# Strassen's seven products in the input projection of a float32 MLP

### What is the reference?

```python
def _moe_ref(x, w_a, w_b, w_out):          # 320 -> 1536 -> 320
    a = x @ w_a
    b = x @ w_b
    return (a * b @ w_out).astype(np.float32)

def _moe2_ref(x, w_in, w_out):             # 320 -> 2048 -> 320
    h = x @ w_in
    g = np.maximum(0.01 * h, h)
    return (g @ w_out).astype(np.float32)

def reference(**kwargs):
    ...
    attn_out = _attn_ref(**attn_kwargs)
    x = attn_out.transpose(0, 2, 1, 3).reshape(B * S, H * D)
    x = _moe_ref(x=x, **moe_kwargs)
    return _moe2_ref(x=x, **moe2_kwargs)
```

### What was edited?

The input projection of the second MLP is done for two tiles of hidden channels at a time (a pair), over two chunks and the two halves of the 320 input channels. Of each operand seven 128-column (weights) or 256-column (activations) blocks are built: four blocks and sums of them. GpSimd builds the sums and splits all seven into parts; a half has 160 channels, and the 32 beyond 128 stand with their rests in a third buffer, so that each product is four matmuls of 256 columns. The first MLP's result is no longer split as it leaves PSUM: it is copied to x1, and from there a DMA brings it into the buffers that GpSimd works on. Products 1 and 2, 5 and 3, and 6, 7 and 4 share a bank each; VectorE adds them, with copies of two partial results that ScalarE takes, into the two hidden tiles of the pair.

```diff
+NPAIR = NT2 // 2
+NM = 7
+A11, A12, S3, A22, S1, S2, S4 = range(NM)
+B11, T1, B21, B22, T3, T2, T4 = range(NM)
+PRODUCTS = {1: (A11, B11), 2: (A12, B21), 3: (S4, B22), 4: (A22, T4), 5: (S1, T1), 6: (S2, T2), 7: (S3, T3)}
...
         OT = 2
-        OUT = (5, 6, 7, 2)
+        OUT = (5, 2, 3, 4)
+        M1_BANK, M5_BANK, M6_BANK = 0, 6, (7, 1)
...
+        def h_bank(k):
+
+            n, x = divmod(k, 2)
+            return M6_BANK[n % 2] if x else M1_BANK
...
+            def load_ops(g):
+
+                groups = [n for n, (c, chunks) in enumerate(SPANS1) if c < 2 * (g + 1)]
+                sp.wait_ge(x1_copied, x1_copies(groups[-1] + 1))
+                sp.wait_ge(rest_added, groups[-1] + 1)
+                if g >= 2:
+                    sp.wait_ge(m_done[4], NPAIR * (g - 1))
...
-            for j in range(NT2):
-                load_w2(j)
+            load_w2(0)
+            load_ops(0)
+            load_ops(1)
+            for p in range(1, NPAIR):
+                load_w2(p)
+            load_ops(2)
...
+            def split(raw_buf, parts_buf, size, low_rows, in_sem, in_count, sums, split_sem, ready, count, pairs):
+
+
+                pool.wait_ge(in_sem, in_count)
+                for k, (out, x, y, op) in enumerate(pairs):
+
+                    if k:
+                        pool.wait_ge(sums, 2 * (len(pairs) * count + k))
+                    for part in range(2):
+                        a, b, c = (operand(raw_buf, size, part, n) for n in (out, x, y))
+                        nc.gpsimd.tensor_tensor(a, b, c, op).then_inc(sums, 1)
+                pool.wait_ge(sums, 2 * len(pairs) * (count + 1))
+                high, low, mixed = (operand(parts_buf, size, part, 0, NM) for part in range(3))
+                rest, whole = (operand(raw_buf, size, part, 0, NM) for part in range(2))
+                nc.gpsimd.tensor_scalar(mixed, rest, 1.0, 1.0, ALU.mult, ALU.mult).then_inc(split_sem, 1)
+                pool.wait_ge(split_sem, 3 * count + 1)
+                nc.gpsimd.tensor_tensor(mixed[low_rows], rest[low_rows], mixed[low_rows].bitcast(F32),
+                                        ALU.subtract).then_inc(split_sem, 1)
+                pool.wait_ge(split_sem, 3 * count + 2)
+                nc.gpsimd.tensor_scalar(high, whole, 1.0, 1.0, ALU.mult, ALU.mult).then_inc(split_sem, 1)
+                pool.wait_ge(split_sem, 3 * count + 3)
+                nc.gpsimd.tensor_tensor(low, whole, high.bitcast(F32), ALU.subtract).then_inc(ready, 1)
...
-            for j in range(NT2):
-                w2_split(j)
+            split_w2(0)
+            split_ops(0)
+            split_ops(1)
+            for p in range(1, NPAIR):
+                split_w2(p)
+            split_ops(2)
...
# ScalarE
+            for n in range(N2 * NPAIR):
+                copy_m1(n)
+                if n:
+                    hidden_high2(2 * n - 1)
+                copy_m5(n)
+                if n == 1:
+                    copy_x1(Tile(TILES1 - 1))
+                elif n > 1 and n % NPAIR == 1:
+                    copy_outputs(n // NPAIR - 1)
+                copy_hidden(2 * n)
+                hidden_high2(2 * n)
+                copy_hidden(2 * n + 1)
+            hidden_high2(2 * N2 * NPAIR - 1)
...
# VectorE
+            def first_sum(n):
+
+                dve.wait_ge(m1_copied, n + 1)
+                dve.wait_ge(m_done[6], n + 1)
+                if n:
+                    dve.wait_ge(c12_done, n)
+                nc.vector.tensor_tensor(m16[:], banks[:, M6_BANK[n % 2], 0:CT], m1_copy[:], ALU.add).then_inc(m16_done, 1)
+
+            def sum_c12(n):
+                dve.wait_ge(m16_done, n + 1)
+                dve.wait_ge(m_done[2], n + 1)
+                dve.wait_ge(m_done[3], n + 1)
+                nc.vector.tensor_tensor(banks[:, M1_BANK, CT:TG], banks[:, M5_BANK, 0:CT], m16[:],
+                                        ALU.add).then_inc(c12_done, 1)
...
+            for n in range(N2 * NPAIR):
+                if n:
+                    hidden_low2(2 * n - 1)
+                first_sum(n)
+                if n > 1 and n % NPAIR == 1:
+                    copy_outputs(n // NPAIR - 1)
+                sum_c12(n)
+                second_sum(n)
+                if n == 1:
+                    add_x1(Tile(TILES1 - 1))
+                gate2(2 * n)
+                hidden_low2(2 * n)
+                sum_c21(n)
+                sum_c22(n)
+                gate2(2 * n + 1)
+            hidden_low2(2 * N2 * NPAIR - 1)
             copy_outputs(N2 - 1)
...
# TensorE
+            def product(m, n):
+
+                g, p = divmod(n, NPAIR)
+                if m == 1:
+                    pe.wait_ge(ops_ready, g + 1)
+                    pe.wait_ge(w2_ready, p + 1)
+                    if n:
+                        pe.wait_ge(low2_done, 2 * n - 1)
+                    else:
+                        pe.wait_ge(copy_done, TILES1)
+                elif m == 6:
+                    if n >= 2:
+                        pe.wait_ge(low2_done, 2 * n - 2)
+                    elif n == 1:
+                        pe.wait_ge(low_done, TILES1)
+                elif m == 5:
+                    if n:
+                        pe.wait_ge(c22_done, n)
+                elif m == 2:
+                    pe.wait_ge(m1_copied, n + 1)
+                elif m == 3:
+                    pe.wait_ge(m5_copied, n + 1)
+                elif m == 7:
+                    pe.wait_ge(m16_done, n + 1)
+                else:
+                    pe.wait_ge(m167_done, n + 1)
+                bank = {1: M1_BANK, 2: M1_BANK, 3: M5_BANK, 5: M5_BANK}.get(m, M6_BANK[n % 2])
+                a, b = PRODUCTS[m]
+                first = m in (1, 5, 6)
+                for k, (pa, pb) in enumerate(((0, 0), (1, 0), (0, 1), (2, 2))):
+                    ins = nc.tensor.matmul(banks[:, bank, 0:CT], operand(pair_r[p], P, pa, a),
+                                           operand(ops_r[g % 2], CT, pb, b), start=(first and k == 0),
+                                           stop=(k == 3), skip_group_check=True)
+                ins.then_inc(m_done[m], 1)
...
-            for t in [Tile(n) for n in range(TILES)]:
+            for t in [Tile(n) for n in range(TILES1)]:
                 project_in(t)
...
-            for n in range(TILES - LAG, TILES):
+
+            for n in range(N2 * NPAIR):
+                for m in (1, 6, 5, 2, 3, 7):
+                    product(m, n)
+                project_out(Tile(TILES1 + 2 * n - 2))
+                product(4, n)
+                project_out(Tile(TILES1 + 2 * n - 1))
+            for n in range(TILES - 2, TILES):
                 project_out(Tile(n))
```

More of the change, by code:

```diff
@@ L35 @@
 MIX = W1H - HALF
-W2C = KC * P + DM
 TWO = HALF + D
@@ L54 @@
 LAG = 2
-EXTRA = 7
 MASKED = -2.0 ** 99
+NPAIR = NT2 // 2
[3 more added lines that the diff above has]
+PRODUCTS = {1: (A11, B11), 2: (A12, B21), 3: (S4, B22), 4: (A22, T4), 5: (S1, T1), 6: (S2, T2), 7: (S3, T3)}
+REST = 32
+AW, BW = NM * P, NM * CT
+PAIRW = 3 * AW + 4 * DM
+OPSW = 3 * BW
+PAIR0_AT = NT1 * W1C + AB
 START = {1: 13, 2: 24, 3: 35, 4: 50, 5: 60}
@@ L96, in __init__ @@
         self.cols = slice(first * CT, self.end_chunk * CT)
[L99 to L102, removed]
+        self.bank = 4 if self.chunks == 1 and self.j % 2 else 1
 def build(nc, gates0_d, gates_row_d, gates_ch_d, qk_d, tok_d, o_d, w1_d, w2_d, out_d):
@@ L151, in build @@
         under_xs.close()
+        under_xs = ExitStack()
+        x1 = below("x1", 3 * T)
+        x1 = x1[:].rearrange("p (k t) -> p k t", t=T)
+        behind_x1 = ExitStack()
+        x1t = sb(behind_x1, "x1_rest", [P, T])
+        behind_x1.close()
+        behind_x1 = ExitStack()
+        out7_f = sb(behind_x1, "last_out_raw", [P, 3 * DM])
+        behind_x1.close()
+        out7_r = below("last_out", 3 * DM, F32R)
+        y_out = below("y_out", NI * DM)
+        y_out = y_out[:].rearrange("p (i d) -> p i d", d=DM)
+        m1_copy = below("m1_copy", CT)
+        m5_copy = below("m5_copy", CT)
+        m16 = below("m1_plus_m6", CT)
+        under_xs.close()
         xs = sb(ctx, "x_parts", [P, 5, T], F32R)
@@ L155, in build @@
         acp = sb(ctx, "a_copy", [P, TG])
-        x1t = sb(ctx, "x1_rest", [HALF, TG])
+        pair_f, pair_r, ops_f, ops_r = {}, {}, {}, {}
+        for pairs, ops, kind, dt in ((pair_f, ops_f, "raw", F32), (pair_r, ops_r, "parts", F32R)):
+            over_w = ExitStack()
+            for p in range(1, NPAIR):
+                pairs[p] = sb(over_w, f"w2_{kind}{p}", [P, PAIRW if p < NPAIR - 1 else PAIR0_AT - (p - 1) * PAIRW], dt)
+            pairs[0] = sb(over_w, f"w2_{kind}0", [P, PAIRW], dt)
+            for g in range(2):
+                ops[g] = sb(over_w, f"x1_{kind}{g}", [P, OPSW], dt)
+            over_w.close()
         over_w = ExitStack()
@@ L250, in build @@
         rest_added = sem("rest_added")
-        xh1_done = sem("xh1_done")
-        xs1_ready = sem("xs1_ready")
+        x1_copied = sem("x1_copied")
```

(159 more changed lines are left out.)

95 lines of the change are left out of this document (47 added, 48 removed).

### What did one profiled run look like?

The page is one execution under the profiler, slowest core; times in us unless marked ns, Lnnn a source line. Parts: engine busy times, 40 slices in busy tenths (PEclk is TensorE's granted clock), DMA queues, the critical chain, the costliest instruction groups (busy, mean ns, idle before and its releaser), DMA issues.

```text
span 433.8 us, 7404 instructions
## 1 busy us (share of the span) xinstructions
PE 426.6 (98%) x2943; PEld 376.9 (87%) x2943; DVE 197.7 (46%) x353; ACT 172.6 (40%) x353; POOL 105.9 (24%) x87
## 2 busy tenths in 40 slices
PE   7899999999999999999999999999999999999997
PEld 6699999999888878888888888999999999999996
DVE  5643757666274446425222226333343333433333
ACT  5677574643552632224222225333333333333332
POOL 1897933140140120069444420000000000000000
PEclk9999999999999999999999999999999999999999
DMA  6989226262070210060111110000010000010001
GB/s 182 379 330 370 109 89 239 72 258 71 0 256 3 70 63 2 1 233 2 66 68 66 66 35 0 2 0 2 0 63 0 2 0 2 20 42 0 2 1 60
DMA packets 11396, 34.97 MB, mean 81 GB/s; under 512 B 1354, under 2 KB 3338, under 8 KB 10082
## 3 DMA queue, kind: packets, MB, share of 16 engines
q1 hardware_dynamic: 10750, 33.34, 21.4%
q10 hardware_dynamic: 612, 1.16, 0.9%
HBM read 32.41 MB, written 2.05 MB: 79 GB/s over the span
## 4 chain that ended last, share of the span: by engine, by line
PE 92%; DMA 4%; ACT 1%; DVE 1%; issue 1%; SPq 0%; ACTq 0%; DVEq 0%
PE banks L1069 49%; PE banks L1107 19%; PE banks L1093 15%; PE banks L934 3%; PE banks L971 2%; DMA w_raw<-w 2%; DMA qk_buf<-qk 2%; PE banks L960 1%; PE banks L980 1%; DMA a_scratch<-a_cum 1%; PE banks L990 1%; PE banks L946 1%; ACT weights L551 0%; ACT y_transposed L569 0%; ACT hidden_high L643 0%
## 5 line engine op out<-in xcount | busy, mean ns | idle before, releaser
L1069 PE MATMUL banks<-x_parts,w_slots 128*128 128x512 f32 (+1 forms) x984 | 196.0, 350 | 0.4 <-ACT a_copy L636 0.3
L1069 PEld LDWEIGHTS banks<-x_parts,w_slots 128*128 128x128 f32 x984 | 158.7, 189 | 23.1 <-issue 0.8
L636 ACT ACTIVATE a_copy<-banks 128x512 f32<-128x512 f32 (+1 forms) x96 | 52.2, 543 | 132.4 <-PE banks L1069 132.2
L643 ACT ACTIVATE hidden_high<-banks 128x512 fp32r<-128x512 f32 (+1 forms) x96 | 52.3, 545 | 101.3 <-DVE banks L848 64.4
L857 DVE TENSOR_TENSOR hidden_low<-banks,hidden_high 128x512 fp32r<-128x512 f32 (+1 forms) x96 | 60.0, 625 | 62.3 <-ACT hidden_high L643 60.0
L848 DVE TENSOR_TENSOR banks<-banks,a_copy 128x256 f32<-128x256 f32 (+1 forms) x48 | 27.0, 563 | 85.4 <-PE banks L1069 78.0
L850 DVE SCALAR_TENSOR_TENSOR banks<-banks,a_copy 128x512 f32<-128x512 f32 x48 | 33.6, 699 | 69.8 <-ACT a_copy L636 69.8
L1093 PE MATMUL banks<-hidden_high,w_slots 128*128 128x256 f32 (+1 forms) x240 | 64.7, 343 | 0.0
L1107 PE MATMUL banks<-w_slots,hidden_high 128*128 128x320 f32 x216 | 47.8, 308 | 0.0
L1093 PE MATMUL banks<-hidden_low,w_slots 128*128 128x256 f32 (+1 forms) x144 | 47.4, 336 | 0.0
L1093 PEld LDWEIGHTS banks<-hidden_high,w_slots 128*128 128x128 f32 x240 | 41.3, 190 | 5.3 <-issue 0.6
(11 more groups left out here) (109 smaller groups left out, 336.0 us busy)
## 6 DMA issues: line engine op xcount, KB each, us to landing
w_raw<-w SPq DMA_DIRECT2D x12, 576.0 KB, 6.4
qk_buf<-qk SPq DMA_DIRECT2D x5, 1024.0 KB, 9.2
weights<-a_scratch SPq DMA_DIRECT2D x5, 1024.0 KB, 7.8
w_raw<-w SPq DMA_DIRECT2D x9, 352.0 KB, 2.7
w_raw_extra<-w SPq DMA_DIRECT2D x7, 352.0 KB, 5.6
tok_buf<-tok SPq DMA_DIRECT2D x6, 320.0 KB, 4.7
tok_buf<-tok SPq DMA_DIRECT2D x5, 336.0 KB, 3.1
o_gate<-og SPq DMA_DIRECT2D x5, 320.0 KB, 2.8
```

Source lines behind the costliest of these rows:

```text
L636: act.activation(acp[:, 0:t.size], banks[:, t.bank if t.layer else 0, 0:t.size], ACT.Identity).then_inc(copy_done, 1)
L643: act.activation(hh[:, t.n % 3, 0:t.size], banks[:, t.bank, 0:t.size], ACT.Identity).then_inc(high_done, 1)
L1069: ins = nc.tensor.matmul(banks[:, bank, 0:t.size], w, xs[:, xi, t.cols], start=(n == 0), stop=(n == len(terms) - 1))
```

### How fast was the old version?

| | before |
|---|---|
| time, median of 3 runs | 434.99 us (434.83 to 435.39) |
| the profiled execution | 435.54 us, span 433.8 us |
| TensorE matmuls (PE) | 426.6 us busy, 98% of the span |
| VectorE (DVE), ScalarE (ACT), GpSimd (POOL) | 46%, 40%, 24% busy |
| chain that ended last | PE 92%; the input projections (L1069) 49% of the span |
| granted TensorE clock | 1.000 |
| GpSimd subtract of 128x1088 (L503), 128x704 (L512) | 2.53 us, 1.71 us |
| GpSimd scale of 128x704 (L510) | 0.78 us |

### Faster or slower?

Run time went up by 5.8%.

| | before | with the change |
|---|---|---|
| median | 435.06 us (434.83 to 435.39, 4 runs) | 460.01 us (459.9 to 460.87, 4 runs) |
| ratio | | 1.0577, 95% interval 1.0563 to 1.0591 |
| span of the profiled execution | 433.8 us | 458.2 us |
| granted TensorE clock, mean | 1.000 | 0.978 |

The kernel became 25 us slower; the time lies 13.5 us above the upper end of the predicted range. The page of the kernel after: busy time of the engines, then the slices (11.5 us each) of TensorE, of GpSimd and of the granted clock.

A forecast was written before the change was run, and what follows sets the result against it. The prediction took TensorE to bound the second MLP: 6.87 + 0.5 = 7.37 us a pair against 7.18, some 4.6 us more over 24 pairs, plus perhaps 1.5 us, from 435.06 to 441.0 us, range 435.5 to 446.5.

The forecast's parts named there:

- some 12 us a pair: GpSimd's larger splits in the second MLP: estimated time per pair, ready only just in time, stretching the range upwards.
- The removed columns: TensorE's products in the second MLP: 3.36 us a pair instead of 3.67, saving 7 us over 24 pairs.
- The stall within a pair: TensorE in each second-MLP pair: about 0.5 us stalled, so 7.37 us against 7.18, some 4.6 us over 24 pairs.
- a chain that ends at the seventh product: Within a pair, first product through copy, splits and first sum: about 2.9 us, with 2.4 us of TensorE products to fill it.
- The 1.5 us allowed for the copies behind each group and for the last hidden tile: Copies behind each group, now in the chain, and a later last hidden tile: perhaps 1.5 us added.
- time to spare: ScalarE and VectorE in the second MLP: copy, gate and split run beside TensorE with idle time; no size given.
- The other way that the prediction named: Second MLP: shorter chain, stalls under 0.1 us a pair, most of 7 us kept: 429.5 us; faster 0.16.

### Why the prediction had the direction right and the size wrong

**The main cause.** The kernel is 25 us slower because GpSimd can't build and split the operands of the first of the three groups as fast as TensorE uses them. Pairs 5 to 8 of that group started 12.9 us apart, the time in which GpSimd does one pair of weights, against 7.24 us where nothing is missing. With the weights of one pair used for all of them, and so 90 us less work on GpSimd and the instructions of the three other compute engines alike, the kernel took 437.5 us instead of 460.0.

**The step that failed.** The prediction put GpSimd at "some 12 us a pair" and the pairs "ready only just in time", and gave it no term in the sum, only a wider range upwards. The rate was nearly right: 12.9 us measured. What was missing was the queue: GpSimd is one engine in program order, and ahead of the second pair's weights stood the first pair's (13.0 us) and the activations of two groups (17.8 us each), the second of which nobody wants before the ninth pair. It could not begin before 189.1 us, when the first weights land, which the loads hold back until the attention is done (in the kernel before it begins on the same weights at 187.8 us, so this was there to be read). So the eighth pair's weights came at 325.4 us, and TensorE would have wanted them at about 305 (254.1 + 7 x 7.24). Adding the pieces up to a finish time, and setting that against the time of use, would have given 20 us. The order alone isn't the fault: with the second group's activations put last, the wait moved to the ninth pair, which started at 328.2 us, and the kernel still took 455.1 us.

The Trainium skill, GPSIMD Engine Reference, section 3.1, gives 4497 ns for a two-input float32 add of 2048 elements; by that page 896 columns are estimated at 1.97 us and 1792 at 3.93. The trace agrees within 7%, with 2.10 us for 896 columns and 4.07 for 1792 of the two-input subtract.

**The removed columns.** The prediction had 3.36 us of products a pair instead of 3.67, 0.3 us less. This held: four matmuls of 256 columns, one of the seven products, take 0.48 us in the kernel after, 3.36 us for all.

**The stall within a pair.** The prediction made it 0.5 us, from a chain that ends at the seventh product; so 7.37 us a pair. Measured are 0.35 us and 7.24 us a pair, so this term was worth 1.4 us in 24 pairs and not 4.6. The durations were right; from the first product's start to the end of the first sum it is 2.6 us (371.07 to 373.67) and not 2.9, because instructions that follow each other on ScalarE or on VectorE overlap by about 0.1 us, which the sum left out. It also left out an earlier wait: about 0.29 us of the stall is already taken ahead of product 3, for ScalarE's copy of product 5, which stands behind the high part of the previous hidden tile; little is then left to wait for at the seventh. The sign was right: more was lost in a pair than the columns saved, and without GpSimd's waits the kernel is still slower than before, by 0.62% (0.46 to 0.78). The 1.5 us allowed for the copies behind each group and for the last hidden tile were about right: some 0.3 us at each of the two inner borders and 0.6 at the end, in the run with one pair's weights.

**What bounds a pair.** The prediction saw one wait within a pair, that of the seventh product for the first sum, and took ScalarE and VectorE to have time to spare beside it. With half of the output projection moved into the gap that this leaves, ahead of product 3, the kernel, with one pair's weights, came down by 1.4 us only (437.5 to 436.1), because the loop in which VectorE and ScalarE take turns, through both hidden tiles of a pair, lasts about as long as TensorE's work, 6.9 us. With, on top of that move, 0.85 us taken out of the loop (most of the second tile's copy and maximum left out) a pair fell to 6.94 us and the kernel to 430.8 us, 1.05% below the one before. The other way that the prediction named, most of the 7 us kept at 429.5 us, was reached to within 1.3 us with three things that the change doesn't have: weights in time, the moved output projection and a shorter loop. Whether the second of them is needed beside the third was not run.

**The clock.** TensorE's granted clock fell to 0.78 to 0.86 on average over stretches of 10 us while it waited. With extra matmuls in the waits it stayed at 1.0 and the kernel took 458.5 us: 1.5 of the 25 us, a difference near the noise, with 1.6 us by the trace. The lower clock is an effect of the waits far more than a cause of the lost time.

### What carries over to other kernels?

When a change moves work to an engine with little to do, its busy share over the whole kernel doesn't say whether it delivers in time: add up, in program order, everything that engine must finish before each use, from the moment its input can arrive, and compare that finish time with the time of use. Fewer columns on the bounding engine paid here only when the side engines' loop through one unit of work (copies, sums, maximum and split of two tiles) was shorter than what the bounding engine had left. Where two engines take turns, compare the sum of their turns with the bounding engine's time, and not the busy share of either. And a lower clock beside a wait can be its effect: keep the engine busy in the wait and see how much comes back.

### What did the runs show of the hardware?

GpSimd's two-input operation took as long on 32 partitions as on 128: in the kernel after, that of 896 columns has these rows (mean ns behind the busy time).

```profile
L609 POOL TENSOR_TENSOR w_parts<-w_raw,w_parts 32x896 fp32r<-32x896 f32 x8 | 16.9, 2116 | 0.7
L614 POOL TENSOR_TENSOR w_parts<-w_raw,w_parts 128x896 fp32r<-128x896 f32 x8 | 16.8, 2100 | 0.7
...
L607 POOL TENSOR_SCALAR w_parts<-w_raw 128x896 fp32r<-128x896 f32 x8 | 7.6, 945 | 0.7
```

The 32 rows of rests cost 2.1 of the 12.9 us of a pair, and the operation with one input took less than half of that with two (0.95 against 2.10 us). On ScalarE and VectorE the profile shows an instruction that is ready start about 0.1 us before the end of the one ahead of it (ScalarE: the copy of product 1 from 371.75 for 0.38 us, the high part behind it from 372.03; VectorE: a low part from 372.65 for 0.69 us, the first sum behind it from 373.26). TensorE's clock showed its two levels: a matmul of 256 columns took 0.12 us ahead of the waits and 0.24 us behind them (ten in 2.48 us from 299.78), 2.4 and 1.2 GHz, the latter after idle times of 3.3 to 4.3 us.
